# A later rounding of the first weight piece, a rearranged last expert tile and an earlier load of V, in a kernel of attention, experts and mixer

## The diff under test

It has four parts. The rounding of the first expert's first piece, `round_first(0)`, moves on ScalarE from the start of group 2 to the start of group 4. In all expert tiles the first product does the eight products with the high part of the tokens ahead of the four with their low part, and waits for the low part only there. For the last expert tile, the transposes of the hidden layer stand in the middle of the second product of the tile before it; VectorE splits the first half of them ahead of its eviction of that second product, and the last second product goes into the bank `ps_x`, starts with its first four blocks as soon as the first half is split, and has the rank sums of the tile before it in its middle. SyncE issues the three loads of V ahead of the last store but one, where it issued them behind it.

```diff
--- before.py
+++ after.py
@@ -344,7 +344,9 @@
 
             act.dma_start(ident, tables_in[:, 0:P]).then_inc(ident_in, 16)
             for group in range(GROUPS + T_LAG):
-                if turned_in(group) < PAIRS:
+                if group == 2 * T_LAG:
+                    round_first(0)
+                if 2 <= turned_in(group) < PAIRS:
                     round_first(turned_in(group) - 1)
                 if group >= T_LAG:
                     evict_probs(group - T_LAG)
@@ -1056,16 +1058,16 @@
                 load_w1(step - 1)
 
         for i in range(LAST_TILE + 1):
+            if i == LAST_TILE - 1:
+                sp.wait_ge(hand.v_clear, 1)
+                for g in range(3):
+                    sp.dma_start(hand.v_raw[RANK * g:RANK * (g + 1), P // 2:P // 2 + SEQ], V).then_inc(hand.v_in, 16)
             store(i)
             if i == LAST_TILE - 4:
                 sp.wait_ge(z_done, EARLY + LATE)
                 load_mixer(0)
             if LAST_TILE - 4 <= i < LAST_TILE:
                 load_mixer(i - LAST_TILE + 5)
-            if i == LAST_TILE - 1:
-                sp.wait_ge(hand.v_clear, 1)
-                for g in range(3):
-                    sp.dma_start(hand.v_raw[RANK * g:RANK * (g + 1), P // 2:P // 2 + SEQ], V).then_inc(hand.v_in, 16)
 
     @block.vector
     def _(dve):
@@ -1082,7 +1084,15 @@
             if i >= 2:
                 dve.wait_ge(ys_out[i % 2], 16 * (i // 2))
                 dve.wait_ge(z_done, i - 1)
-            nc.vector.tensor_scalar(ys[i % 2][:, :], ps_y[:, :], prob_slot[:, i:i + 1], None, ALU.mult).then_inc(y_done, 1)
+            ps = ps_x if i == LAST_TILE else ps_y
+            nc.vector.tensor_scalar(ys[i % 2][:, :], ps[:, :], prob_slot[:, i:i + 1], None, ALU.mult).then_inc(y_done, 1)
+
+        def hidT_split(i, half):
+            cols = slice(BANK * half, BANK * (half + 1))
+            dve.wait_ge(t_ps, 2 * i + half + 1)
+            nc.vector.tensor_copy(hidT_hi[:, cols], ps_t[half][:, :]).then_inc(t_hi_done, 1)
+            dve.wait_ge(t_hi_done, 2 * i + half + 1)
+            nc.vector.tensor_tensor(hidT_lo[:, cols], ps_t[half][:, :], hidT_hi[:, cols], ALU.subtract).then_inc(t_done, 1)
 
         def tile(i):
             for half in range(2):
@@ -1091,14 +1101,15 @@
                 nc.vector.tensor_scalar(hid[:, cols], ps_h[half][:, :], 0.0, None, ALU.max).then_inc(hid_done[half], 1)
             if i < LAST_TILE:
                 xT_split(i + 1)
+            if i == LAST_TILE:
+                hidT_split(i, 0)
+                y_evict(i - 1)
+                hidT_split(i, 1)
+                return
             if i:
                 y_evict(i - 1)
             for half in range(2):
-                cols = slice(BANK * half, BANK * (half + 1))
-                dve.wait_ge(t_ps, 2 * i + half + 1)
-                nc.vector.tensor_copy(hidT_hi[:, cols], ps_t[half][:, :]).then_inc(t_hi_done, 1)
-                dve.wait_ge(t_hi_done, 2 * i + half + 1)
-                nc.vector.tensor_tensor(hidT_lo[:, cols], ps_t[half][:, :], hidT_hi[:, cols], ALU.subtract).then_inc(t_done, 1)
+                hidT_split(i, half)
             if i == 0:
                 take_probabilities(dve)
             if i == LAST_TILE - 1:
@@ -1130,23 +1141,35 @@
             return pe.value_load(tile_rank1[0:1, i:i + 1], min_val=1, max_val=EXPERTS)
 
         def first_product(i):
-            pe.wait_ge(xT_done, i + 1)
+            pe.wait_ge(xT_hi_done, i + 1)
             rank1 = rank_of(i)
             pe.wait_ge(wa_ready, rank1)
             pe.sem_inc(passed, 1)
             for half in range(2):
                 if i:
                     pe.wait_ge(hid_done[half], i)
-                for c in range(DC):
-                    hi, lo = (bass.ds((rank1 % 2) * (4 * WC) + lo * WC + c * FF + BANK * half, BANK) for lo in range(2))
-                    xc = slice(P * c, P * (c + 1))
-                    for j, (x, w) in enumerate(((xT_hi, hi), (xT_hi, lo), (xT_lo, hi))):
-                        ins = nc.tensor.matmul(ps_h[half][:, :], x[:, xc], weights[:, w], start=(c == 0 and j == 0), stop=(c == DC - 1 and j == 2))
+                for lo_x in range(2):
+                    if lo_x and half == 0:
+                        pe.wait_ge(xT_done, i + 1)
+                    for c in range(DC):
+                        hi, lo = (bass.ds((rank1 % 2) * (4 * WC) + lo * WC + c * FF + BANK * half, BANK) for lo in range(2))
+                        xc = slice(P * c, P * (c + 1))
+                        for x, w in ((xT_lo, hi),) if lo_x else ((xT_hi, hi), (xT_hi, lo)):
+                            ins = nc.tensor.matmul(ps_h[half][:, :], x[:, xc], weights[:, w], start=(c == 0 and w is hi and not lo_x),
+                                                   stop=(c == DC - 1 and lo_x == 1))
                 ins.then_inc(h_ps[half], 1)
                 if half == 0 and i >= 2:
                     rank_sums(i - 2)
 
-        def second_product(i):
+        def y_products(ps, rank1, ms):
+            for m in ms:
+                hi, lo = (bass.ds((rank1 % 2) * (4 * WC) + (2 + lo) * WC + m * DM, DM) for lo in range(2))
+                for j, (h, w) in enumerate(((hidT_hi, hi), (hidT_hi, lo), (hidT_lo, hi))):
+                    ins = nc.tensor.matmul(ps[:, :], h[:, P * m:P * (m + 1)], weights[:, w], start=(m == 0 and j == 0), stop=(m == FC - 1 and j == 2))
+            return ins
+
+        def second_product(i, between=None):
+
             rank1 = rank_of(i)
             pe.wait_ge(wb_ready, rank1)
             if i:
@@ -1155,11 +1178,21 @@
                 pe.wait_ge(routed["prob"], 1)
             pe.wait_ge(t_done, 2 * i + 2)
             pe.sem_inc(passed, 1)
-            for m in range(FC):
-                hi, lo = (bass.ds((rank1 % 2) * (4 * WC) + (2 + lo) * WC + m * DM, DM) for lo in range(2))
-                for j, (h, w) in enumerate(((hidT_hi, hi), (hidT_hi, lo), (hidT_lo, hi))):
-                    ins = nc.tensor.matmul(ps_y[:, :], h[:, P * m:P * (m + 1)], weights[:, w], start=(m == 0 and j == 0), stop=(m == FC - 1 and j == 2))
-            ins.then_inc(y_ps, 1)
+            y_products(ps_y, rank1, range(FC // 2))
+            if between is not None:
+                between(i + 1)
+            y_products(ps_y, rank1, range(FC // 2, FC)).then_inc(y_ps, 1)
+
+        def last_product():
+
+            rank1 = rank_of(LAST_TILE)
+            pe.wait_ge(wb_ready, rank1)
+            pe.wait_ge(t_done, 2 * LAST_TILE + 1)
+            pe.sem_inc(passed, 1)
+            y_products(ps_x, rank1, range(FC // 2))
+            rank_sums(LAST_TILE - 1)
+            pe.wait_ge(t_done, 2 * LAST_TILE + 2)
+            y_products(ps_x, rank1, range(FC // 2, FC)).then_inc(y_ps, 1)
 
         def rank_sums(i):
 
@@ -1167,12 +1200,7 @@
             nc.tensor.matmul(hand.ps_z[:, :], xs(i)[:, DM:XW], ys[i % 2][:, :], start=(i == 0),
                              stop=(i == LAST_TILE), skip_group_check=True).then_inc(z_done, 1)
 
-        def tile(i):
-            first_product(i)
-            if i < LAST_TILE:
-                x_transposes(i + 1)
-            if i:
-                second_product(i - 1)
+        def turn_hidden(i):
             for half in range(2):
                 pe.wait_ge(hid_done[half], i + 1)
                 if i:
@@ -1181,14 +1209,23 @@
                     m = 4 * half + j
                     ins = nc.tensor.transpose(ps_t[half][:, P * j:P * (j + 1)], hid[:, P * m:P * (m + 1)], ident)
                 ins.then_inc(t_ps, 1)
+
+        def tile(i):
+            first_product(i)
+            if i == LAST_TILE:
+                second_product(i - 1, turn_hidden)
+                return
+            x_transposes(i + 1)
+            if i:
+                second_product(i - 1)
+            turn_hidden(i)
             if i == 0:
                 slot_probabilities(pe)
 
         x_transposes(0)
         for i in range(LAST_TILE + 1):
             tile(i)
-        rank_sums(LAST_TILE - 1)
-        second_product(LAST_TILE)
+        last_product()
         rank_sums(LAST_TILE)
 
 
```

## The program it belongs to

```python
scores = where(causal, -1e9, scale * q @ k.T + minimum(-(cum[:, None] - cum[None, :]), 0))
x = softmax(scores) @ v                                   # heads side by side: 4 x 576 x 512

e = argmax(x[b, s] @ w_gate)  if  s == 0 or sigmoid(x[b, s] @ w_local) < 0.5  else  prev_e
out[b, s] = softmax(x[b, s] @ w_gate)[e] * (maximum(x[b, s] @ w1[e], 0) @ w2[e])   # 512 -> 1024 -> 512

u = out + (out.transpose(0, 2, 1) @ U @ V).transpose(0, 2, 1)                      # rank 32
result = u + maximum(u @ w_ch1, 0) @ w_ch2                                         # 512 -> 2048 -> 512
```

## The kernel as it stood

| what | value |
|---|---|
| median of 3 runs | 1024.1 us (1024.07 to 1024.62) |
| the profiled execution's own time | 1026.06 us |
| its span in the profile | 1024.2 us |
| mean granted TensorE clock | 0.993 |
| TensorE (PE) busy | 988.2 us, 96% |
| VectorE (DVE) busy | 423.7 us, 41% |
| GpSimd (POOL) busy | 364.7 us, 36% |
| ScalarE (ACT) busy | 297.8 us, 29% |

### Its profile

One profiled execution on the slowest core, in us unless ns is written; L12 is line 12 of the kernel. 1 busy time (PEld: TensorE's weight loads), 2 busy tenths in 40 slices (PEclk: granted clock), 3 DMA queues, 4 the chain that ended last, 5 costly groups with the idle time before them and its releaser, 6 DMA issues.

```text
span 1024.2 us, 16114 instructions
## 1 busy us (share of the span) xinstructions
PE 988.2 (96%) x5719; PEld 794.6 (78%) x5719; DVE 423.7 (41%) x1015; ACT 297.8 (29%) x694; POOL 364.7 (36%) x514
## 2 busy tenths in 40 slices
PE   5899999998999999999999979999999999999998
PEld 3677777776777777787777769888888888888887
DVE  5477777757344444444444435321221212122111
ACT  1677777770303332223100016311111111110110
POOL 5778777721677775557300024310010001000000
PEclk9899999999999999999999999999999999999999
DMA  7577656512586654436202343020020002001001
GB/s 170 131 193 178 166 155 165 150 47 59 151 260 184 174 178 151 131 115 186 73 21 95 112 142 114 1 62 1 1 83 1 1 1 83 1 1 42 0 1 42
DMA packets 119393, 97.84 MB, mean 96 GB/s; under 512 B 83762, under 2 KB 86195, under 8 KB 119316
## 3 DMA queue, kind: packets, MB, share of 16 engines
q1 hardware_dynamic: 99604, 54.45, 19.2%
q10 hardware_dynamic: 16272, 29.43, 10.0%
q0 software_dynamic: 3440, 12.91, 4.2%
HBM read 79.52 MB, written 17.54 MB: 95 GB/s over the span
## 4 chain that ended last, share of the span: by engine, by line
PE 71%; DVE 3%; DMA 2%; issue 0%; POOL 0%; ACT 0%; DVEq 0%; POOLq 0%
PE ps_hm L1459 19%; PE ps_ym L1475 15%; PE ps_y L1161 13%; PE ps_h L1144 13%; PE ps_z L1475 4%; PE ps_t L1182 2%; PE ps_z L1167 2%; PE ps_x L1120 1%; DMA xw_raw<-in_w 1%; DMA xs_early<-x_dram,idx 1%; PE ps_ut L1445 1%; DMA x<-ys_dram,slot_flat 0%; PE ps_u L1436 0%; DVE in_row L781 0%; DVE hidT_lo L1101 0%
## 5 line engine op out<-in xcount | busy, mean ns | idle before, releaser
L965 POOL TENSOR_TENSOR weights<-xw_raw,weights 128x512 fp32r<-128x512 f32 x112 | 143.5, 1290 | 68.6 <-ACT weights L1026 67.1
L1359 DVE SCALAR_TENSOR_TENSOR hT_lo<-ps_hm,hT_hi 128x512 fp32r<-128x512 f32 (+1 forms) x80 | 51.0, 638 | 251.0 <-ACT hT_hi L1414 250.9
L1144 PE MATMUL ps_h<-weights,xT_hi 128*128 (+1 forms) x400 | 139.1, 429 | 1.6 <-DVE xT_lo L1076 1.6
L1414 ACT ACTIVATE hT_hi<-ps_hm 128x512 fp32r<-128x512 f32 (+1 forms) x80 | 44.4, 555 | 295.9 <-PE ps_hm L1459 295.7
L1161 PE MATMUL ps_y<-weights,hidT_hi 128*128 (+1 forms) x400 | 128.1, 401 | 2.3 <-DVE hidT_lo L1101 1.9
L1026 ACT CAST weights<-xw_raw 128x512 fp32r<-128x512 f32 x112 | 68.9, 620 | 189.4 <-DMA xw_raw<-in_w 105.8
L1280 POOL DMA_INDIRECT x<-ys_dram,slot_flat x18 | 17.0, 947 | 293.7 <-DMA out_y<-x 182.7
L1459 PE MATMUL ps_hm<-uT_hi,wa_hi 128*128 128x512 f32 (+1 forms) x320 | 119.5, 373 | 0.4 <-DVE wa_lo L1316 0.4
L1459 PE MATMUL ps_hm<-uT_hi,wa_lo 128*128 128x512 f32 (+1 forms) x320 | 117.9, 368 | 0.0
L1459 PE MATMUL ps_hm<-uT_lo,wa_hi 128*128 128x512 f32 (+1 forms) x320 | 117.8, 368 | 0.0
L1144 PEld LDWEIGHTS ps_h<-weights,xT_hi 128*128 128x128 f32 x400 | 74.1, 190 | 27.1 <-issue 12.8
(11 more groups left out here) (208 smaller groups left out, 1640.1 us busy)
## 6 DMA issues: line engine op xcount, KB each, us to landing
xw_raw<-in_w ACTq DMA_DIRECT2D x112, 256.0 KB, 2.9
cum_bc<-cum_dram SPq DMA_DIRECT2D x32, 288.0 KB, 3.9
ys_dram<-ys SPq DMA_DIRECT2D x25, 256.0 KB, 3.0
out_y<-x SPq DMA_DIRECT2D x18, 256.0 KB, 2.1
q_raw<-in_q SPq DMA_DIRECT2D x32, 128.0 KB, 2.5
k_raw<-in_k SPq DMA_DIRECT2D x32, 128.0 KB, 2.5
v_raw<-in_v SPq DMA_DIRECT2D x32, 128.0 KB, 3.1
pre_raw<-in_w SPq DMA_DIRECT2D x16, 256.0 KB, 3.8
```

The source lines that it names most:

```text
L965: nc.gpsimd.tensor_tensor(piece(rank, p, 1), w_raw[(k - 1) % RAW], piece(rank, p, 0), ALU.subtract).then_inc(raw_used, 1)
L1144: ins = nc.tensor.matmul(ps_h[half][:, :], x[:, xc], weights[:, w], start=(c == 0 and j == 0), stop=(c == DC - 1 and j == 2))
L1359: nc.vector.scalar_tensor_tensor(hT_lo[g % RING][:, 0:w], ps_h[g % 2][:, 0:w], 0.0, hT_hi[g % RING][:, 0:w], ALU.max, ALU.subtract).then_i ...
L1414: nc.scalar.activation(hT_hi[g % RING][:, 0:w], ps_h[g % 2][:, 0:w], ACT.Relu).then_inc(h_hi_done, 1)
```

## Expected

TensorE, busy 96% of the span, was taken as the bound, so only its idle places could gain: 6.7 + 1.0 + 0.7 + 1.9 = 10.3 us, giving 1013.8 us, between 1011.0 and 1018.0 us.

## On the chip

New time over old: 0.9869, so faster.

The changed kernel takes 1009.83 us (median of 4 runs, 1009.15 to 1011.43), against 1024.09 us (4 runs, 1021.15 to 1024.62): the ratio is 0.9869, with a 95% interval of 0.9846 to 0.9891, so 11.2 to 15.8 us less. The prediction was 1013.8 us with a range from 1011.0 us: right in its direction, too small by about 4 us of 14.3 us. The profiled execution took 1011.43 us, the longest of the four; its span is 1009.6 us.

A forecast was written before the change was run, and what follows sets the result against it.

The forecast's parts named there:

- TensorE's wait: Start of attention: TensorE idles 6.67 us for ScalarE's eviction, held up by a weight load; rounding later saves 6.7 us.
- The clock behind it: After attention's opening idle stretch, clock 0.79 over 14 us; some of the shortfall should go, put at 1 us.
- absorb the earlier start: In attention, GpSimd's bias tiles run ahead of their readers and were expected to allow a start 6.7 us earlier.
- The first tile's term: Experts' first tile: TensorE waits 1.60 us for tokens, the last 0.69 us for their low part; saves 0.7 us.
- The last tile's term: Experts' last tile: the new order fills TensorE's wait for the split hidden layer with half the last product; 1.9 us.
- The row's 1.94 us: Profile row at the experts' last tile: TensorE waits 1.94 us for the split hidden layer.
- V's loads: Loads at the end of the experts, needed only after the last product; counted as nothing.
- The strongest rival: Experts' first products: taking weight addresses anew costs 0.1 us at each of 200, 20 us, about 1034 us; slower 0.05.

## Review

### Why the prediction was right in its direction and too small

The main cause of the measured gain is the one that the prediction named. At the start of attention ScalarE waited 9.12 us for the first weight piece, whose load had been issued only at 22.61 us, and held up the eviction that TensorE needed. Rounding that piece later, with nothing else changed, gave a ratio of 0.9917 (0.9889 to 0.9944), 8.5 us of the 13.4 us that the whole change gives by its ratio; loading the piece earlier and leaving the rounding in place gave the same 0.9917 (0.9894 to 0.9939).

The forecast added 6.7 us for TensorE's wait, 1.0 us for the clock, 0.7 us for the first tile and 1.9 us for the last, 10.3 us. Its mechanisms were right; the step that failed is the size of its terms, above all of those for the experts. For the start of attention it had 7.7 us, and the later rounding alone gave 8.5 us. For the experts it had 2.6 us, and all parts but the rounding gave 5.2 us (ratio 0.9949, 0.9934 to 0.9964). The terms were the recorded idle time of one trace, and the clock behind an idle stretch was counted at the start alone; behind the last tile's wait it was put at nothing, without a reason. Term by term:

- The wait, put at 6.7 us, gave 7.47 us (the first product with V from 29.24 to 21.77 us). The rest is that the work ahead of it ended earlier too: the scores that precede it began at 21.34 us instead of 22.07 us. That is not the change's doing: of the four other traces in which the piece was loaded and rounded as before, three show these scores at 21.34 to 21.41 us. The wait itself was 6.39 to 7.87 us long in the four traces that had it unfilled, and the forecast stood on one of the shorter ones.
- The clock behind it, put at 1 us, came to 1.14 us in this pair of traces: from that product to the second rounding it took 12.82 us before and 11.68 us after. The 1 us had no working behind it, so the agreement is luck in part; the three other traces with the unfilled wait took 12.99 to 13.53 us there, which makes 1.3 to 1.9 us.
- GpSimd was expected to absorb the earlier start, and did: near attention's end the lead was 10.43 us. Not foreseen was that a shift between engines changes their collisions: five times before, a 0.16 us addition on VectorE took about 0.7 us beside a GpSimd instruction at a place where that cost TensorE 0.36 us; in the trace after, slowed additions fell only where they cost TensorE nothing. That is 1.8 us in all. With the addition removed from the kernel before, the same 1.80 us went from attention in the trace, though no gain shows in that run's time (ratio 0.9991, 0.9977 to 1.0006). It is no fixed gain of the change: with the rounding alone moved, or the piece alone loaded earlier, three of these steps stayed.
- The first tile's term, 0.7 us, was 0.84 us: from its transposes to its first product it took 2.35 us before and 1.51 us after. The new order of the first products that brings it was not run alone.
- The last tile's term, 1.9 us, gave 2.4 us in the trace, alone as in the whole change (ratio alone 0.9976, 0.9962 to 0.9991, so 2.5 us). The row's 1.94 us count from the modelled end of the instruction before the wait. Counted from start to start the same wait is 2.53 us long, where three products of such a tile otherwise start within 0.70 us, 0.23 us each; 2.53 less 0.23 is 2.3 us, near the 2.4 us measured. And the old order could cost more than its trace showed: with only the rounding changed, the same wait was followed by a clock of 0.57 and the last tile took 1.54 us longer; so it did in three of five traces with the old order, and in none of three with the new one.
- Of the 5.2 us that all parts but the rounding gave, the last tile's 2.5 us, measured alone, and the first tile's 0.84 us explain 3.3 us. The low clock behind the old last tile cannot explain the other 1.9 us, since both kernels have the new last tile and were timed against the same kernel before. But the executions differ in clock: the median of the mean granted clock was 0.994 over the seven with all parts but the rounding and 0.9915 over the eight with the last tile alone (0.992 in the kernel before). Of some 1020 us that difference is a shortfall of 2.5 us, enough to hold the 1.9 us. Whether the new order of the first products has a part in it, or chance, is open; the intervals are wide enough for chance.
- V's loads were counted as nothing. With the old last tile V had landed in time in all five traces, so there was nothing to gain. With the new last tile and V's loads left where they were, ScalarE waited for V until 1.76 us behind the last eviction, but the mixer's first large product came 11.93 us behind it, no later than the 12.19 us of the whole change. So the count of nothing fits these traces; no run has the loads alone.
- The strongest rival, that finer addressing would hold TensorE up in every tile, did not happen: in the middle of the experts one tile takes 13.44 us before and 13.43 us after.

The range was too narrow because it was drawn as if one trace stood for all executions. Of 33 executions of the kernel before, the mean granted clock had a median of 0.992; four of the changed kernel had 0.9975. Of spans of about 1023 and 1008 us these are shortfalls of 8.2 and 2.5 us. Not all of that is lost time, since TensorE is also idle or waiting in such stretches, but the prediction had counted 1 us for the clock, at one place.

### What to carry to other kernels

A load that stands late in the order in which one engine issues its loads can stop another engine that seems to be off the path: look for the engine whose program order holds an optional piece of work ahead of a needed one, and move either the work later or its load earlier. When an idle stretch of TensorE is closed, count it from start to start and add what the clock costs behind it. A term read from one trace holds for that execution's clock; give it a range from stretches of the trace at either clock, and ask at every wait that the change closes what the clock does behind it.

### What the runs showed of the hardware

GpSimd's instructions held up a small one of VectorE: an addition on 128x4 elements took 0.16 us at its shortest and up to 0.70 us beside a GpSimd instruction (0.92 us once after the change), while a reciprocal of the same size took 0.18 us in all 40 groups. The Trainium skill, page "SBUF — State Buffer", section "Who interferes with whom", says that a `tensor_scalar` on VectorE can, when its operands meet certain conditions, use the pair of ports that VectorE shares with GpSimd, and that whichever engine issues first keeps the pair for its whole instruction. The trace agrees: the addition that began at 70.09 us ended at 70.77 us, 0.02 us behind the GpSimd instruction that had begun at 70.01 us.

The granted clock fell behind idle time in some executions and not in others. Behind the long wait at the start of the kernel before it stood at 0.50, half speed, the lower of its two levels; 0.57 and 0.79 are means of stretches that have some of both levels, and 1.00 is the upper one:

```profile
28.00:32.00 4.00, 2.76 (x18) 2.46 (x19) 0.68 (x3) 3.55 (x10) 3.27 (x7) 0.50 0.57 112
```

After the same wait of 1.93 or 1.94 us before the last product it stayed at 1.00 in the kernel before, and fell to a mean of 0.57 over 4 us with the later rounding alone. The long wait at the start was followed by a low clock in all four traces that still had it unfilled, and by none in the three traces without it.
